# First tile's x @ w_in by halves of x, zero products in its gaps, and the last output products bank by bank

## The edit

The first tile's x is kept in two PSUM places, pieces 0 and 2 (head pairs p = 0, 1) in one and pieces 1 and 3 in another, and is split and multiplied by halves. The high-weight products of the first half stand ahead of the last `values` of the tile. The zeros lie in a buffer of their own and the zero products write another bank; four more of them are issued. Score banks of the second tile change. GpSimd takes piece 0 of w_in from ScalarE and does it before two normalisations and the late tables; the loads of values(0) and of piece 2 come earlier. In the last step the output products go bank by bank. Two VectorE sums per step (`mix` 22 and u4) stand ahead of the split of the next x, and `low(STEPS - 1, 12)` ahead of a copy.

```diff
+    zeros = wp_hi[:, 0, 0:BANK]
-    warm_ps = score_ps[3]
+    warm_ps = half_of(hidden_ps, 1)
+    first_half_ps = score_ps[0][:, 0:2 * P]
-    early_score_ps = [score_ps[0], score_ps[1], x_t_ps, score_ps[2], half_of(hidden_ps, 0), half_of(hidden_ps, 1),
-                      score_ps[0], score_ps[1]]
+    early_score_ps = [score_ps[0], score_ps[1], x_t_ps, score_ps[2], score_ps[3], score_ps[1], score_ps[2], score_ps[0]]
...
+    def x_at(t, k):
+        if t == 0 and k % 2 == 0:
+            return first_half_ps[:, k // 2 * P:(k // 2 + 1) * P]
+        return x_t_ps[:, k * P:(k + 1) * P]
...
-    ACT_WEIGHTS = (0, 2, 3)
-    POOL_WEIGHTS = (1,)
+    ACT_WEIGHTS = (2, 3)
+    POOL_WEIGHTS = (0, 1)
+    W_LOW_ORDER = (0, 2, 1, 3)
...
+            load_values(0)
             load_keys_queries(1)
-            load_values(0)
             load_weight(0)
+            load_weight(2)
             load_weight(1)
             load_values(1)
-            load_weight(2)
...
# GpSimd
             normalise(0, 0)
-            late_table(0)
-            late_table(1)
+            split_in_high(0)
             normalise(0, 2)
             normalise(0, 3)
             split_in_high(1)
+            late_table(0)
+            late_table(1)
...
# TensorE
+            def first_hidden_high(k):
+                pe.wait_ge(*((first_half_lo_done, 1) if k % 2 == 0 else (x_lo_done, 1)))
+                pe.wait_ge(*w_high(k))
+                for n in range(2):
+                    for x in (x_hi, x_lo):
+                        nc.tensor.matmul(hidden_ps[:, n * BANK:(n + 1) * BANK], x[:, k * P:(k + 1) * P],
+                                         w_in_hi[:, k, n * BANK:(n + 1) * BANK], start=(k == 0 and x is x_hi), stop=False)
+
+            def first_hidden_low(k):
+                pe.wait_ge(w_lo_done, W_LOW_ORDER.index(k) + 1)
+                for n in range(2):
+                    last = nc.tensor.matmul(hidden_ps[:, n * BANK:(n + 1) * BANK], x_hi[:, k * P:(k + 1) * P],
+                                            w_in_lo[:, k, n * BANK:(n + 1) * BANK], start=False, stop=(k == W_LOW_ORDER[-1]))
+                if k == W_LOW_ORDER[-1]:
+                    last.then_inc(hidden_done, 1)
...
                 scores(1, 0)
+                keep_warm(2)
                 turn_probs(0, 0)
                 keep_warm(3)
                 turn_probs(0, 1)
                 values(0, 0)
-                keep_warm(1)
+                keep_warm(2)
                 turn_probs(0, 2)
                 values(0, 1)
-                keep_warm(1)
+                keep_warm(2)
                 turn_probs(0, 3)
                 values(0, 2)
+                first_hidden_high(0)
                 values(0, 3)
+                first_hidden_high(2)
                 scores(1, 1)
-                hidden(0, 0)
                 turn_probs(1, 0)
-                hidden(0, 1)
+                first_hidden_low(0)
+                first_hidden_high(1)
+                first_hidden_low(2)
                 turn_probs(1, 1)
-                hidden(0, 2)
+                first_hidden_high(3)
+                first_hidden_low(1)
                 scores(2, 0)
-                hidden(0, 3)
+                first_hidden_low(3)
                 values(1, 0)
...
+            def use_last():
+                j, b = STEPS - 1, (STEPS - 1) % 2
+                pe.wait_ge(act_lo_done, act_count(j, 22))
+                pe.wait_ge(act_lo_done, act_count(j, 12))
+                for i in range(3):
+                    for c in (22, 12):
+                        chunk = c // 10 - 1
+                        for m, (a, w) in enumerate(((act_hi, wo_hi), (act_hi, wo_lo), (act_lo, wo_hi))):
+                            last = nc.tensor.matmul(out_ps[3 + i][:, :], a[c][:, i * P:(i + 1) * P], w[b][:, chunk, :],
+                                                    start=False, stop=(c == 12 and m == 2))
...
# ScalarE
-                split_w(0)
-                x_high(0)
+                first_x_high(0)
                 exps(1, 1)
+                split_w(2)
+                first_x_high(1)
                 early_normalise(1, 0)
-                split_w(2)
-                copy_probs_t(1, 0)
                 split_w(3)
                 exps(1, 2)
+                copy_probs_t(1, 0)
...
# VectorE
                 mask(1, 1)
+                first_x_low(0)
                 copy_probs_t(0, 3)
                 split_w(0)
-                x_low(0)
                 reciprocals(1, 0)
+                first_x_low(1)
+                mask(1, 2)
+                split_w(2)
+                mask(1, 3)
                 split_w(1)
-                split_w(2)
-                mask(1, 2)
-                mask(1, 3)
+                reciprocals(1, 1)
                 split_w(3)
-                reciprocals(1, 1)
                 mask(2, 0)
                 mask(2, 1)
+                copy_probs_t(1, 2)
                 hidden_max(0)
-                copy_probs_t(1, 2)
...
+                mix(j, 22)
+                mix(j, "u4")
                 if j in X_SET_LATE:
                     x_set_low(1, X_SET_LATE[j])
                 elif j in MIX_LATE:
                     mix_x(1, MIX_LATE[j])
-                mix(j, 22)
-                mix(j, "u4")
```

More of the change, by code:

```diff
@@ L352, in attention_then_two_blocks @@
     pv_done = sem("pv_done")
+    first_half_hi_done = sem("first_half_hi_done")
+    first_half_lo_done = sem("first_half_lo_done")
     x_hi_done = sem("x_hi_done")
@@ L446, in head_pair, with first_x, first_blocks @@
         return 2 * unit + half
+    def x_at(t, k):
+        if t == 0 and k % 2 == 0:
+            return first_half_ps[:, k // 2 * P:(k // 2 + 1) * P]
+        return x_t_ps[:, k * P:(k + 1) * P]
+    def first_x(half):
+        if half == 0:
+            return first_half_ps.rearrange("p (a n) -> p a n", a=2)
+        return x_t_ps.rearrange("p (a b n) -> p a b n", a=2, b=2)[:, :, 1, :]
+    def first_blocks(of, half):
+        return of[:, :].rearrange("p (a b n) -> p a b n", a=2, b=2)[:, :, half, :]
     def score_bank(t, p):
@@ L697, in _ @@
         def _(pool):
-            nc.gpsimd.memset(x_hi[:, 0:P].bitcast(F32), 0.0).then_inc(first_zeros_made, 1)
+            nc.gpsimd.memset(zeros[:, 0:P].bitcast(F32), 0.0).then_inc(first_zeros_made, 1)
             nc.gpsimd.iota(rel_i[:, :], pattern=[[-1, KEYS]], base=BEFORE, channel_multiplier=1).then_inc(iotas_made, 1)
@@ L908, in scores @@
                     pe.wait_ge(raw_loaded[t % 2], 64 * (t // 2 + 1))
-                if (t, half) == (1, 1):
+                if (t, half) == (1, 0):
                     pe.wait_ge(masked_done, 2)
+                elif (t, half) == (1, 1):
+                    pe.wait_ge(masked_done, PAIRS)
+                    pe.wait_ge(first_half_lo_done, 1)
                 elif (t, half) == (2, 0):
@@ L948, in values @@
                     after(pe, x_lo_done, t)
-                if (t, p) == (0, 0):
+                if (t, p) == (0, 2):
                     pe.wait_ge(masked_done, 3)
                 pe.wait_ge(probs_t_done, PAIRS * t + p + 1)
-                if p == PAIRS - 1:
+                if p == PAIRS - 1 or (t, p) == (0, 1):
                     with pe.If(wide > 0):
@@ L955, in values @@
                         for k in range(KD):
-                            last = nc.tensor.transpose(x_t_ps[:, k * P:(k + 1) * P], wide_x[:, k * P:(k + 1) * P],
-                                                       identity[:, :])
+                            if t == 0 and (k % 2 == 0) != (p == 1):
+                                continue
+                            last = nc.tensor.transpose(x_at(t, k), wide_x[:, k * P:(k + 1) * P], identity[:, :])
                         last.then_inc(pv_done, 1)
@@ L965, in products @@
                 unit, half = unit_and_half(p)
-                at = head_pair(p) * P
+                x_t = x_at(t, head_pair(p))
                 for e in range(2):
@@ L969, in products @@
                     if opens(t):
-                        last = nc.tensor.matmul(x_t_ps[e * DH:(e + 1) * DH, at:at + P], v_sb[t % 2][:, 0, h * DH:(h + 1) * DH],
+                        last = nc.tensor.matmul(x_t[e * DH:(e + 1) * DH, :], v_sb[t % 2][:, 0, h * DH:(h + 1) * DH],
                                                 probs_t[p][:, e * P:(e + 1) * P], start=True, stop=True)
@@ L973, in products @@
                     for c in range(2):
-                        last = nc.tensor.matmul(x_t_ps[e * DH:(e + 1) * DH, at:at + P],
+                        last = nc.tensor.matmul(x_t[e * DH:(e + 1) * DH, :],
                                                 v_sb[t % 2][0:HALF_KEYS, c, h * DH:(h + 1) * DH],
@@ L984, in hidden @@
                     after(pe, he_done, t)
[L985 to L988, removed]
                 for n in range(2):
@@ L1051, in step, with keep_warm @@
                 scores(i + 2, 1)
-            def keep_warm(n):
+            def keep_warm(n, to=warm_ps):
                 for _ in range(n):
```

(29 more changed lines are left out.)

## What the kernel has to compute

```python
scores = scale * q @ k.T            # keys: 8 global ones and the last 96
scores = scores + bias[distance];  a = exp(scores - max) / (sum + 1e-9)
x = a @ v                           # reshaped to 1536 tokens x 512
h = x @ w_in                        # 512 -> 1024
solu = h * softmax(h);  ln = (solu - mean) / sqrt(var + 1e-6) * g_ln
x1 = ln @ w_out                     # 1024 -> 512
h2 = x1 @ w2_in                     # 512 -> 2048
out = (h2 * sigmoid(h2)) @ w2_out   # 2048 -> 512
```

## The kernel as it stood

| | |
|---|---|
| median of 3 runs | 470.03 us |
| profiled execution's own time | 471.22 us |
| its span | 469.4 us |
| TensorE busy | 462.5 us (99%) |
| VectorE busy | 320.0 us (68%) |
| ScalarE busy | 269.7 us (57%) |
| GpSimd busy | 213.0 us (45%) |
| mean granted TensorE clock | 0.996 |

### Profiler output for the unedited kernel

One profiled execution on the slowest core, in us unless ns is written; L12 is line 12 of the kernel. 1 busy time (PEld: TensorE's weight loads), 2 busy tenths in 40 slices (PEclk: granted clock), 3 DMA queues, 4 the chain that ended last, 5 costly groups with the idle time before them and its releaser, 6 DMA issues.

```text
span 469.4 us, 7810 instructions
## 1 busy us (share of the span) xinstructions
PE 462.5 (99%) x2710; PEld 408.0 (87%) x2710; DVE 320.0 (68%) x710; ACT 269.7 (57%) x571; POOL 213.0 (45%) x296
## 2 busy tenths in 40 slices
PE   8899999999999999999999999999999999999997
PEld 5678888888888999999888888888999999999995
DVE  6787677787676799899666856674566455645542
ACT  5787788887785485535645354544554445444522
POOL 6547787899463364005552255234423442244200
PEclk9899999999999999999999999999999999999999
DMA  8995333333100200022220222022043220220003
GB/s 231 283 298 147 98 101 96 91 92 99 39 7 1 89 1 1 1 89 91 89 75 16 91 89 75 16 91 89 24 160 133 89 92 0 89 91 0 1 1 135
DMA packets 14753, 38.78 MB, mean 83 GB/s; under 512 B 1896, under 2 KB 1896, under 8 KB 14712
## 3 DMA queue, kind: packets, MB, share of 16 engines
q1 hardware_dynamic: 14552, 37.88, 26.0%
q10 hardware_dynamic: 160, 0.37, 0.3%
HBM read 35.10 MB, written 3.15 MB: 81 GB/s over the span
## 4 chain that ended last, share of the span: by engine, by line
PE 94%; DVE 2%; DMA 1%; ACT 1%; issue 0%; SPq 0%; POOL 0%; DVEq 0%; POOLq 0%
PE hidden_ps L1152 24%; PE hidden_ps L991 15%; PE even_ps L1175 9%; PE side_ps L1175 9%; PE odd_ps L1175 9%; PE even_ps L1029 6%; PE odd_ps L1029 6%; PE odd_ps L974 4%; PE odd_ps L940 4%; PE even_ps L924 2%; PE side_ps L1003 2%; PE side_ps L924 2%; DMA q_raw<-q_t 1%; PE odd_ps L934 1%; PE odd_ps L970 1%
## 5 line engine op out<-in xcount | busy, mean ns | idle before, releaser
L886 POOL TENSOR_TENSOR wo_lo<-w_raw,wo_hi 128x512 fp32r<-128x512 f32 x32 | 41.4, 1315 | 169.0 <-ACT wo_hi L1426 169.0
L1438 ACT ACTIVATE act_hi<-mix_c 128x384 fp32r<-128x384 f32 x64 | 33.6, 525 | 98.1 <-DVE mix_c L1816 97.0
L713 POOL TENSOR_SCALAR probs<-probs,exp_inv 128x232 f32<-128x232 f32 (+1 forms) x92 | 45.0, 506 | 18.1 <-DVE exp_inv L1597 17.2
L1251 ACT ACTIVATE probs<-logits,low_logit 128x232 f32<-128x232 f32 (+1 forms) x96 | 44.2, 463 | 5.1 <-DVE low_logit L1583 3.4
L1816 DVE TENSOR_TENSOR mix_u<-hidden_ps,mix_p 128x384 f32<-128x384 f32 x16 | 8.9, 558 | 51.1 <-PE hidden_ps L1152 51.1
L991 PE MATMUL hidden_ps<-w_in_hi,x_hi 128*128 128x512 f32 x96 | 42.1, 438 | 0.8 <-DVE x_lo L1696 0.8
L1821 DVE TENSOR_TENSOR act_lo<-mix_c,act_hi 128x384 fp32r<-128x384 f32 x64 | 35.6, 558 | 6.8 <-ACT mix_c L1439 6.1
L991 PE MATMUL hidden_ps<-w_in_hi,x_lo 128*128 128x512 f32 x96 | 38.3, 399 | 0.0
L991 PE MATMUL hidden_ps<-w_in_lo,x_hi 128*128 128x512 f32 x96 | 38.2, 398 | 0.0
L1439 ACT ACTIVATE mix_c<-mix_c 128x384 f32<-128x384 f32 x64 | 32.5, 508 | 0.0
L1787 DVE TENSOR_TENSOR sums_lo<-w_sums,wa_hi 128x1024 fp32r<-128x1024 f32 x16 | 19.6, 1225 | 15.2 <-ACT wa_hi L1416 15.1
(11 more groups left out here) (223 smaller groups left out, 1422.6 us busy)
## 6 DMA issues: line engine op xcount, KB each, us to landing
w_raw<-w SPq DMA_DIRECT2D x16, 1024.0 KB, 4.9
k_raw<-k_t SPq DMA_DIRECT2D x23, 232.0 KB, 3.8
v_sb<-v_win SPq DMA_DIRECT2D x10, 448.0 KB
out<-out_sb SPq DMA_DIRECT2D x12, 256.0 KB, 2.0
q_raw<-q_t SPq DMA_DIRECT2D x23, 128.0 KB, 3.9
w_in_raw<-w_in SPq DMA_DIRECT2D x4, 512.0 KB, 7.0
w_out_f<-w_out SPq DMA_DIRECT2D x4, 512.0 KB, 8.3
v_sb<-v_win SPq DMA_DIRECT2D x4, 128.0 KB
```

Of the source, the lines that this page charges most:

```text
L713: last = nc.gpsimd.tensor_scalar(probs[p][:, e, 0:wide_of(t)], probs[p][:, e, 0:wide_of(t)], exp_inv[:, p, e:e + 1], 0.0, ALU.mult, ALU.add)
L886: nc.gpsimd.tensor_tensor(wo_lo[j % 2][:, c, :], w2_raw[j % 2][:, c, BANK:2 * BANK], wo_hi[j % 2][:, c, :].bitcast(F32), ALU.subtract).the ...
L1251: last = nc.scalar.activation(probs[p][:, e, 0:wide_of(t)], logits[b][:, e, 0:wide_of(t)], ACT.Exp, scale=-1.0, bias=low_logit[:, b, e:e + ...
L1438: nc.scalar.activation(act_hi[c][:, :], mix_c[c][:, :], ACT.Silu)
```

## Expected

TensorE, busy 99% of the span, was taken as the bound. Up to 1.7 + 0.8 = 2.5 us could come free, not all kept: about 1.1 us less, 468.9 us, range 468.0 to 470.4.

## Measured

The kernel now needs 0.65% more time.

The changed kernel took 473.18 us, the median of 5 runs (471.98 to 473.78), against 470.12 us for the kernel before, measured beside it (5 runs, 469.7 to 470.58). The ratio is 1.0065 with a 95% interval of 1.0054 to 1.0075: slower by 3.06 us. The forecast was 468.9 us, 1.1 us less than the kernel before.

What follows compares the result with a forecast made beforehand.

Steps and rivals of the forecast that it cites:

- The later keys: Front of the kernel: loading values ahead of the second tile's keys delays these keys by about 1 us.
- The clock, 1.7 us of gain: TensorE from 17 to 21 us: the half-level clock costs 1.7 us, which comes free if the clock holds.
- GpSimd's conversion ahead of two normalisations: First tile: converting w_in piece 0 (1.04 us, landing near 11.9 us) first makes probs (0,2) ready about 1 us later.
- an end near 24.2 us: TensorE, first tile: its products end near 24.2 us instead of 25.9, after 8.7 us of queued work.
- The first x product at 15.3 us: TensorE, first tile: the first x @ w_in product starts near 15.3 us; before, it started at 16.92 us.
- The sums moved on VectorE, priced at 0: Moved VectorE sums: they sit where TensorE waited for nothing, so the effect is 0.
- VectorE as the next limit, a gain of at most 1.2 us: VectorE, tile 2's first mask to x_lo (31.5 us): nearly pauseless, can start only 0.7 to 1.2 us earlier; shift lasts.
- The output products bank by bank, 0 to 0.2 us: Kernel's end: last copy still starts near 466.3 us; an earlier store of its neighbours gives 0 to 0.2 us.
- The other side named in the prediction, 470.9 us: Before 15 us, wider gaps; clock drops anyway, first x products 0.8 us later, giving 470.9 us; chance of slower 0.16.

## Afterwards

### Why the prediction was wrong

The main cause of the slower time is the order of work on the helper engines. With three orders on GpSimd and VectorE put back together the time fell by 2.44 us (473.18 to 470.74), of the 3.06 us lost. By the single runs the largest share is GpSimd's. In the changed kernel it waited 2.31 us for a weight piece with probs that TensorE needed soon queued behind it, and tables that could have filled the wait. Putting the first tables into that wait made the changed kernel 0.99 us faster (473.18 to 472.19), and putting two normalisations ahead of the piece's conversion, at the end of the series, gave another 0.97 us (470.41 to 469.44). VectorE's order is second: 0.95 us for its work around the first step of the last two layers (473.18 to 472.23), and 0.50 us, by difference, for a row maximum set behind a copy. The later keys cost 0.33 us. The sum is 0.99 + 0.97 + 0.95 + 0.50 + 0.33 = 3.74 us, which is 473.18 - 469.44. The kernel before is at 470.0, so what remains of the change, with all these orders put back, is worth 0.6 us. The single terms are read in this series; in another sequence they may come out otherwise. The 2.44 us of the three orders together and the 0.97 us at the end stand clear of the scatter. The single terms of 0.99, 0.95, 0.50 and 0.33 us are loose: each could well be half as large, or half as large again.

- **The clock, 1.7 us of gain: wrong by its basis.** The prediction took the half clock that the trace of the kernel before shows from 17 to 21 us as part of the kernel's time. That profiled execution took 471.22 us and the median of the timed ones 470.03: it stood beside the trace that this run was 1.2 us slow. In 4 of 23 later runs of the kernel before (and 2 of 21 after these) the mean clock read 0.996, and the 4 had a median of 471.02 us; in the other 19 it read 0.999 or 1.000, and the median was 469.94. The term in the median was 0, and where the half clock does come it costs 1.1 us and not 1.7. The kernel before with four more zero products had the full clock in its trace and took 470.06 us, no less than without them. The Trainium skill, on the page TensorE: Matmul & The Clock Gate, section What's actually happening, says that activity releases the clock and that the window in which it is judged runs freely, so that the same program can meet it differently. The Trainium skill tells this of the clock's rise at a kernel's start. The runs here show one program with 0.996 in some executions and 1.000 in most; why it is so they do not show.
- **GpSimd's conversion ahead of two normalisations: right in kind, priced once instead of twice.** It was expected to delay the first tile's third pair of probs, (0,2), by 1 us. Their turn (TensorE's transposition) started at 14.06 us, against 12.84 in a full-clock trace of the kernel before with more zeros. Then the prediction let the products run on to an end near 24.2 us. It had left out what the same move does to the rest of GpSimd's queue: the tables in a block from 16.72 to 21.60, and the second tile's probs behind them. TensorE stood still 1.38 us for these. The values that follow the first tile's products started at 26.93 us, 2.7 us later than forecast. In the full-clock trace they started at 24.85, so an end at 24.2 would still have been a gain of 0.65 us, and 26.93 is a loss of 2.08. The wait of 1.38 us, priced at nothing, is the largest single part of that loss in the trace.
- **The first x product at 15.3 us: late.** It started at 16.08. That is still 1.15 us earlier than at full clock before (17.23), but the turns of probs ahead of it came 1.2 us later, so the queue as a whole won nothing by it. The prediction put 8.7 us of work behind it; even with the tables put back it took 9.13 us (16.08 to 25.21), and 10.85 in the changed kernel. Its own terms, 15.3 and 8.7, add up to 24.0 and not to the 24.2 that it wrote.
- **The sums moved on VectorE, priced at 0: wrong, 0.95 us.** The prediction argued that TensorE waited for nothing there. That shows only that there was some slack, not how much. What cost was the new order in the first step of the last two layers, which the diff shown ahead leaves out: there low parts of the next step's weights went behind the sums and one more sum ahead of the activations' low parts. The subtractions for act_lo (those low parts) moved by 2.1 us against GpSimd's work, from 1.5 us ahead of its start to 0.6 us behind it, and took 3.21 us for two instead of 1.07. TensorE then waited 0.88 us. With this order alone put back they took 1.07 us again, the wait was gone and the kernel took 472.23 us, 0.95 less. The Trainium skill, on the page SBUF — State Buffer, section Who interferes with whom, says that a VectorE instruction with two inputs in SBUF contends with a GpSimd instruction that reads SBUF. The trace agrees: both act_lo subtractions have two SBUF inputs and lie beside GpSimd's two subtractions, which themselves took 3.36 us instead of 2.54.
- **VectorE as the next limit, a gain of at most 1.2 us: not reached.** The time never came down to where it would bind. With all orders put back the third tile began 0.77 us earlier than in the full-clock trace of the kernel before with more zeros, which is the size that this step had named.
- **The output products bank by bank, 0 to 0.2 us: right.** The last copy starts 3.06 us before the end against 3.10.
- **The other side named in the prediction, 470.9 us** (wider gaps by GpSimd and the later keys, the clock drops, the first x products 0.8 us later): right about the gaps, since TensorE's wait for the second tile's queries grew from 0.42 to 1.62 us; wrong about the clock, which stayed full in all 5 timed runs of the changed kernel, and about the x products, which came earlier; and too small, since it counted neither the tables nor the act_lo subtractions.

What is open: how rare the half clock is with more zero products (1 of 11 runs against 4 of 23 is too little to tell), and the row maximum's share, which was found only by difference. The two sums moved in each later step of the last two layers, and the output products bank by bank, were not put back alone; TensorE has no wait there in either trace. How the row maximum's place reaches TensorE was not followed.

### What to carry to other kernels

Before a wait is put at the head of an in-order queue, write down everything that is queued behind it and who needs it first: here a 2.3 us wait for a transfer held up probs, and pushed 1.6 us of tables, which fit into it, ahead of other probs. Ahead of any gain read from a trace, hold the profiled run's own time against the median of the timed ones; if it is slower by more than the runs scatter, part of what the trace shows is that run's alone. That no engine waited at a place does not mean that work may be moved there at no cost: look at what it will then run beside.

### What the hardware showed that was not expected

- The two act_lo subtractions took 1.07 us alone and 3.21 us beside GpSimd's subtractions, while those grew from 2.54 to 3.36 us. Together they lost 2.14 + 0.82 = 2.96 us, most of it on VectorE's side. Part of GpSimd's share can belong to VectorE's sums_lo, which was still running when GpSimd began and kept its length (1.22 us against 1.23 before).
- The same effect worked the other way at the two subtractions that the change moved. Before, they ran beside GpSimd's sums of weights; in the changed kernel GpSimd was idle. The first two rows are of the kernel before, the last two of the changed one:

```profile
217.21 1.23 DVE L1772 TENSOR_TENSOR raw_lo<-w_raw,wa_hi 128x512 fp32r<-128x512 f32 x1
218.37 0.96 DVE L1776 TENSOR_TENSOR raw_lo<-w_raw,wa_hi 128x256 fp32r<-128x256 f32 x1
...
223.47 0.68 DVE L1844 TENSOR_TENSOR raw_lo<-w_raw,wa_hi 128x512 fp32r<-128x512 f32 x1
224.07 0.42 DVE L1848 TENSOR_TENSOR raw_lo<-w_raw,wa_hi 128x256 fp32r<-128x256 f32 x1
```

VectorE won 1.1 us there and lost 2.1 us at act_lo, and only the second stood in TensorE's way.
- TensorE's clock fell to the half level (0.50 from 18 to 20 us) after a stretch in which it was busy 1.69 of 3 us, and stayed full after a similar stretch of 1.92 of 3 us in the kernel with more zeros. The kernel before itself had a full mean clock in 19 of 23 runs. Those runs left no trace, but with the same program in all of them, the order of work alone does not seem to decide it.
